# Attention row sums taken from a 65th value column, and value loads reordered

## The diff under test

The value tiles `VW` and the block-diagonal global values `VG` get a 65th column: ones, so that the value matmuls also give each row's sum of exps. The exps of the local units no longer accumulate row sums; VectorE reads them from PSUM, behind a wait for the value matmuls. The global unit keeps the accumulated sum. The even pair's global blocks and six of the eight second-window tiles are asked for one unit sooner, and the even pair's loads are six DMAs where there were four.

```diff
-    VW, at = place(at, "v_windows", [P, 2, 2, 2, QT, D], F32)
-    VG, at = place(at, "v_global_blocks", [P, 2, QT, D], F32)
+    VW, at = place(at, "v_windows", [P, 2, 2, 2, QT, DS], F32)
+    VG, at = place(at, "v_global_blocks", [P, 2, QT, DS], F32)
...
-    V_DMAS = 4
+    V_DMAS = (6, 4)
...
+            def load_v_ahead(j, first=False):
+                if not first:
+                    sp.wait_ge(s_O, STEPS * j - 3)
+                tiles = second_windows(j, 0).rearrange("(h m p) d -> h p m d", h=2, p=P)
+                for h in range(2):
+                    sp.dma_start(VW[:, 0, 1, h, 0:QT - 1, 0:D], tiles[h, :, 0:QT - 1, :]).then_inc(s_v[0], 16)
...
             def load_v(j, z, first=False, last=False):
                 i = 2 * j + z
                 two = bass.ds(2 * i, 2)
                 if not first:
                     sp.wait_ge(s_O, STEPS * j if z else STEPS * j - 2)
+                if z == 0:
+                    sp.dma_start(VW[:, 0, 1, :, QT - 1, 0:D],
+                                 second_windows(j, 0).rearrange("(h m p) d -> m p h d", h=2, p=P)[QT - 1, :, :, :]
+                                 ).then_inc(s_v[0], 16)
...
+                if z == 0:
+                    return
...
                 for z in range(2):
                     first_job_piece(2 * j + z, z, w1[0, bass.ds(j * P, P), z * PC:(z + 1) * PC])
                     load_qk(2 * j + (z + 2), z)
+                load_v_ahead(j)
                 for z in range(2):
                     load_v(j, z)
...
+            def load_blocks(j, z, first=False):
+                i = 2 * j + z
+                if not first:
+                    pool.wait_ge(s_O, STEPS * j if z else STEPS * j - 3)
                 for n in range(QT):
-                    pool.dma_start(VG[n * SG:(n + 1) * SG, z, n, :],
+                    pool.dma_start(VG[n * SG:(n + 1) * SG, z, n, 0:D],
...
             for j in range(1, DUOS):
+                load_blocks(j, 0)
                 for r in (0, 1, 3, 4):
                     pack_px(j, r)
                     if r < 2:
                         load_vg(j, r)
+                    if r == 1:
+                        load_blocks(j, 1)
...
                         a = act.activation(sm[:, t, :], sm[:, t, :], ACT.Exp, bias=nb[:, z, c, t:t + 1],
-                                           scale=SCALE, accum_out=rs[:, z, c, t:t + 1])
+                                           scale=SCALE)
...
-                dve.wait_ge(s_exp, n + 1)
-                dve.tensor_scalar(rse[:, z, c, 0:w], rs[:, z, c, 0:w], 1e-9, None, ALU.add).then_inc(s_re, 1)
+                blocks = bank(O_B, QT * DS).rearrange("p (n d) -> p n d", d=DS)
+                if r == GLOBAL:
+                    dve.wait_ge(s_exp, n + 1)
+                    sums = rs[:, z, c, 0:1]
+                else:
+                    dve.wait_ge(s_O, n + 1)
+                    sums = blocks[:, :, D:DS].rearrange("p n o -> p (n o)")
+                dve.tensor_scalar(rse[:, z, c, 0:w], sums, 1e-9, None, ALU.add).then_inc(s_re, 1)
...
+            dve.memset(VW[:, :, :, :, :, D:DS], 1.0).then_inc(s_v1, 1)
+            dve.memset(VG[:, :, :, D:DS], 0.0).then_inc(s_v1, 1)
+            dve.wait_ge(s_v1, 2)
+            for n in range(QT):
+                dve.memset(VG[n * SG:(n + 1) * SG, :, n, D:DS], 1.0).then_inc(s_v1, 1)
...
-                    pe.matmul(bank(O_B, QT * D), PG[:, par, :], VG[:, z, :, :].rearrange("p n d -> p (n d)"),
+                    pe.matmul(bank(O_B, QT * DS), PG[:, par, :], VG[:, z, :, :].rearrange("p n d -> p (n d)"),
                               start=True, stop=False)
                     for n2 in range(QT):
                         t, h = divmod(n2, 2)
                         for u in range(2):
-                            m = pe.matmul(bank(O_B)[u * QU:(u + 1) * QU, n2 * D:(n2 + 1) * D],
+                            m = pe.matmul(bank(O_B)[u * QU:(u + 1) * QU, n2 * DS:(n2 + 1) * DS],
```

More of the change, by code:

```diff
@@ L41, in local_global_attention_moe_elu @@
     KEYS = SG + LOC
+    DS = D + 1
     GK = SL + SG
@@ L297, in local_global_attention_moe_elu @@
         s_v = [sem(f"v_in{z}") for z in range(2)]
+        s_v1 = sem("v_ones_ready")
         s_vg = [sem(f"v_global_in{z}") for z in range(2)]
@@ L385, in _, with second_windows @@
             v_rows = v_n.rearrange("h s d -> (h s) d")
+            def second_windows(j, z):
+                start = 2 * SL * (2 * j + z) + WINDOW
+                return v_rows[start:start + 2 * SL, :] if isinstance(j, int) else v_rows[bass.ds(start, 2 * SL), :]
+            def load_v_ahead(j, first=False):
[4 more added lines that the diff above has]
+                    sp.dma_start(VW[:, 0, 1, h, 0:QT - 1, 0:D], tiles[h, :, 0:QT - 1, :]).then_inc(s_v[0], 16)
             def load_v(j, z, first=False, last=False):
@@ L391, in load_v @@
                     sp.wait_ge(s_O, STEPS * j if z else STEPS * j - 2)
-                sp.dma_start(VW[SG:P, z, 0, :, 0, :],
+                if z == 0:
+                    sp.dma_start(VW[:, 0, 1, :, QT - 1, 0:D],
+                                 second_windows(j, 0).rearrange("(h m p) d -> m p h d", h=2, p=P)[QT - 1, :, :, :]
+                                 ).then_inc(s_v[0], 16)
+                sp.dma_start(VW[SG:P, z, 0, :, 0, 0:D],
                              v_n[two, 0:P - WINDOW, :].rearrange("h s d -> s h d")).then_inc(s_v[z], 16)
                 for h in range(2):
-                    sp.dma_start(VW[:, z, 0, h, 1:QT, :],
+                    sp.dma_start(VW[:, z, 0, h, 1:QT, 0:D],
                                  v_n[bass.ds(2 * i + h, 1), P - WINDOW:SL - WINDOW, :].rearrange(
                                      "o (m p) d -> p (o m) d", p=P)).then_inc(s_v[z], 16)
-                windows = VW[:, z, 1, :, :, :].rearrange("p h m d -> p (h m) d")
+                if z == 0:
+                    return
+                windows = VW[:, z, 1, :, :, 0:D].rearrange("p h m d -> p (h m) d")
                 start = 2 * SL * i + WINDOW
-                if last and z == 1:
+                if last:
                     end = 2 * SL * (i + 1)
@@ L416, in _ @@
             load_global_rows(sp, qgr, qg_p, 0, 0)
+            load_v_ahead(0, first=True)
             load_v(0, 0, first=True)
@@ L438, in _ @@
                 first_job_piece(n, z, w2[0, (n - HALF) * P:(n - HALF + 1) * P, :])
+                if z == 0:
+                    load_v_ahead(DUOS - 1)
                 load_v(DUOS - 1, z, last=z == 1)
@@ L517, in _ @@
         def _(pool):
-            nc.gpsimd.memset(VG[:, :, :, :], 0.0).then_inc(s_vz, 1)
+            nc.gpsimd.memset(VG[:, :, :, 0:D], 0.0).then_inc(s_vz, 1)
             nc.gpsimd.memset(ident[:, :], 0.0).then_inc(s_steps, 1)
@@ L539, in load_vg @@
             def load_vg(j, z, first=False):
-                i = 2 * j + z
-                two = bass.ds(2 * i, 2)
                 if not first:
                     pool.wait_ge(s_O, STEPS * j if z else STEPS * j - 2)
-                pool.dma_start(VW[0:SG, z, 0, :, 0, :], vg_p[:, two, :]).then_inc(s_vg[z], 16)
+                two = bass.ds(4 * j + 2 * z, 2)
+                pool.dma_start(VW[0:SG, z, 0, :, 0, 0:D], vg_p[:, two, :]).then_inc(s_vg[z], 16)
+            def load_blocks(j, z, first=False):
+                i = 2 * j + z
+                if not first:
+                    pool.wait_ge(s_O, STEPS * j if z else STEPS * j - 3)
                 for n in range(QT):
-                    pool.dma_start(VG[n * SG:(n + 1) * SG, z, n, :],
+                    pool.dma_start(VG[n * SG:(n + 1) * SG, z, n, 0:D],
                                    vg_p[:, bass.ds(2 * i + n % 2, 1), :].rearrange("s o d -> s (o d)")
@@ L557, in _ @@
             for z in range(2):
+                load_blocks(0, z, first=True)
                 load_vg(0, z, first=True)
@@ L936, in attn_out @@
                     dst = dst.rearrange("p (t h d) -> p t h d", t=2, d=D)[:, :, 0:2, :]
-                    dve.tensor_tensor(dst, bank(O_B, QT * D).rearrange("p (t h d) -> p t h d", t=2, h=2),
+                    dve.tensor_tensor(dst, blocks[:, :, 0:D].rearrange("p (t h) d -> p t h d", t=2),
                                       ri[:, z, c, :].rearrange("p (t h) -> p t h", t=2).unsqueeze(3).to_broadcast(
@@ L1350, in attn_O @@
                 if r % 3 == 0 or r == GLOBAL:
-                    pe.wait_ge(s_v[1 if r else 0], 16 * V_DMAS * j + 16 * V_DMAS)
+                    pe.wait_ge(s_v[1 if r else 0], 16 * V_DMAS[1 if r else 0] * (j + 1))
                     pe.wait_ge(s_vg[1 if r else 0], 16 * VG_DMAS * j + 16 * VG_DMAS)
@@ L1354, in attn_O @@
                     pe.wait_ge(s_ve, 16)
+                if isinstance(j, int) and j == 0 and r == 0:
+                    pe.wait_ge(s_v1, 2 + QT)
                 pe.wait_ge(s_P1c, n + 1)
@@ L1377, in attn_O @@
                             m = pe.matmul(bank(O_B)[g * SG:(g + 1) * SG, 0:D], probs[:, g * SG:(g + 1) * SG],
```

(2 more changed lines are left out.)

## The computation

```python
def sm(s):
    s = s - np.max(s, axis=-1, keepdims=True)
    e = np.exp(s)
    return e / (np.sum(e, axis=-1, keepdims=True) + 1e-09)
...
s_g = scale * np.matmul(q_g, k_all.transpose(0, 1, 3, 2))
out_g = np.matmul(sm(s_g), v_all)
s_ll = np.where(np.abs(pos[:, None] - pos[None, :]) <= 32, scale * q_l @ k_l.T, -1e9)
s_lg = scale * np.matmul(q_l, k_g.transpose(0, 1, 3, 2))
out_l = np.matmul(sm(concat([s_lg, s_ll])), np.concatenate([v_g, v_l], axis=2))
```

## Where the time went without the edit

| | before |
|---|---|
| time, median of 3 | 827.12 us |
| the profiled execution: time, span | 827.3 us, 825.4 us |
| granted TensorE clock, mean | 0.988 |
| TensorE matmul busy | 784.8 us (95%) |
| VectorE busy | 431.5 us (52%) |
| ScalarE busy | 406.0 us (49%) |
| 94 to 110 us: TensorE, VectorE, ScalarE busy of 16 us | 15.27, 11.22, 15.38 us |
| one pass of the loop, from one copy of the global unit's transposes to the next (108.97, 124.73) | 15.76 us |

### One profiled run, no edit

How to read it: one execution, slowest core, us unless ns; L and a number is a source line. 1 busy time by engine, 2 the same in 40 slices (tenths; PEclk the granted TensorE clock), 3 DMA queues, 4 the chain that set the end, 5 groups by cost and what they waited for, 6 DMA issues and landing times.

```text
span 825.4 us, 17136 instructions
## 1 busy us (share of the span) xinstructions
PE 784.8 (95%) x5117; PEld 648.7 (79%) x5118; DVE 431.5 (52%) x1137; ACT 406.0 (49%) x942; POOL 123.8 (15%) x248
## 2 busy tenths in 40 slices
PE   4999999988999999999989999999999999999994
PEld 3766776667888888878878898888899888889993
DVE  2667678677584564584276553444344343443441
ACT  5889998344254554574265544333333343334332
POOL 8334544201111111101100001000100100001001
PEclk9999999999999999999999999999999999999998
DMA  7677774571172672785164010001101100101010
GB/s 191 162 169 183 178 165 147 201 297 47 52 242 84 208 241 90 241 280 203 38 214 156 14 39 39 1 14 39 52 1 32 46 13 1 31 22 52 0 26 38
DMA packets 106205, 87.62 MB, mean 106 GB/s; under 512 B 75508, under 2 KB 77044, under 8 KB 106164
## 3 DMA queue, kind: packets, MB, share of 16 engines
q1 hardware_dynamic: 94212, 67.89, 28.2%
q0 software_dynamic: 8112, 17.57, 6.0%
q10 hardware_dynamic: 3840, 1.62, 0.8%
HBM read 71.59 MB, written 15.20 MB: 105 GB/s over the span
## 4 chain that ended last, share of the span: by engine, by line
PE 85%; ACT 4%; DVE 3%; issue 2%; POOL 2%; DMA 1%; SPq 1%; ACTq 1%; POOLq 0%; DVEq 0%
PE ps L1625 23%; PE ps L1615 22%; PE ps L1514 12%; PE ps L1537 12%; PE ps L1526 2%; PE ps L1366 2%; PE ps L1289 2%; PE ps L1332 1%; PE ps L1312 1%; PE ps L1361 1%; PE ps L1594 1%; PE ps L1496 1%; PE ps L1418 1%; ACT scores L702 1%; ACT weights_hi L712 1%
## 5 line engine op out<-in xcount | busy, mean ns | idle before, releaser
L858 ACT ACTIVATE h_relu<-ps 128x384 f32<-128x384 f32 (+1 forms) x80 | 42.7, 534 | 164.2 <-DVE h_min L1261 160.2
L1615 PE MATMUL ps<-x2T_hi,weights_hi 128*128 128x384 f32 (+1 forms) x320 | 114.9, 359 | 0.8 <-ACT h_relu L858 0.7
L1615 PE MATMUL ps<-x2T_hi,weights_lo 128*128 128x384 f32 (+1 forms) x320 | 114.5, 358 | 0.0
L1615 PE MATMUL ps<-x2T_lo,weights_hi 128*128 128x384 f32 (+1 forms) x320 | 114.2, 357 | 0.0
L1625 PE MATMUL ps<-weights_hi,elu_hi 128*128 128x512 f32 x272 | 108.2, 398 | 0.6 <-DVE weights_lo L947 0.6
L1625 PE MATMUL ps<-weights_hi,elu_lo 128*128 128x512 f32 x272 | 106.6, 392 | 0.0
L1625 PE MATMUL ps<-weights_lo,elu_hi 128*128 128x512 f32 x272 | 106.4, 391 | 0.0
L1265 DVE SCALAR_TENSOR_TENSOR h_relu<-h_min,h_relu 128x384 f32<-128x384 f32 (+1 forms) x80 | 49.0, 612 | 90.7 <-ACT h_min L859 90.7
L1261 DVE TENSOR_SCALAR h_min<-ps 128x384 f32<-128x384 f32 (+1 forms) x80 | 48.7, 608 | 72.5 <-PE ps L1615 72.5
L1268 DVE TENSOR_TENSOR elu_lo<-h_relu,elu_hi 128x384 fp32r<-128x384 f32 (+1 forms) x80 | 49.0, 612 | 50.7 <-ACT elu_hi L861 50.7
L861 ACT ACTIVATE elu_hi<-h_relu 128x384 fp32r<-128x384 f32 (+1 forms) x80 | 45.4, 568 | 54.3 <-DVE h_relu L1265 54.3
(11 more groups left out here) (260 smaller groups left out, 1455.9 us busy)
## 6 DMA issues: line engine op xcount, KB each, us to landing
stage_a<-in_moe_w SPq DMA_DIRECT2D x64, 256.0 KB, 3.8
stage_b<-in_moe_w SPq DMA_DIRECT2D x48, 256.0 KB, 5.0
y_sorted<-y_row POOLq DMA_DIRECT2D x20, 256.0 KB, 2.5
x_rows<-x_tiles SPq DMA_DIRECT2D x4, 1024.0 KB
expert_raw<-in_moe_w SPq DMA_DIRECT2D x4, 1024.0 KB, 8.7
q_rows<-in_q_l SPq DMA_DIRECT2D x30, 128.0 KB, 2.7
v_windows<-in_v_l SPq DMA_DIRECT2D x15, 256.0 KB, 3.3
k_rows<-in_k_l SPq DMA_DIRECT2D x28, 128.0 KB, 2.7
```

Source lines behind the costliest of these rows:

```text
L858: act.activation(rl[:, f % 2, 0:w], bank(U_B[f % 2], w), ACT.Relu).then_inc(s_rl, 1)
L1615: a = pe.matmul(bank(U_B[f % 2], w), wt[:, k * F2 + f * P:k * F2 + (f + 1) * P], x[:, k, 0:w], start=(k == 0 and x is x2h[z] and wt is wh) ...
```

## Expected

TensorE, nearly always issuing, was taken to bound the attention loop, with ScalarE as full. A net 0.1 to 0.3 us more a pass, times seven or so passes, gave 1 to 2 us more: 829.0 us, range 822 to 834.

## Timing with the edit

The kernel now needs 0.67% more time.

The changed kernel takes 832.1 us (median of 4, 830.96 to 833.28) where the kernel before took 826.68 us beside it: a ratio of 1.0067, 95% interval 1.0043 to 1.0091. It is slower by 0.67%. The profiled execution has a span of 829.4 us, 4.0 us over that of before.

The account below looks back on a forecast made before the run.

Parts of the forecast that it names:

- the prediction's mechanism: Attention loop: VectorE's later output delays the maxima and so two score steps a pass; slower was given 0.44.
- there is no wait for value loads in this stretch: Attention loop's chain of waits: no wait for value loads found, so asking for them sooner gains little.
- the add and the reciprocal move behind the value matmuls: VectorE, each ordinary unit: both (159 and 178 ns) now stand between value matmuls' end and scaled output, about 0.5 us.
- two score steps a pass start 0.4 to 0.5 us late: Units that also split a weight piece: VectorE has no room, so TensorE's next scores start 0.4 to 0.5 us later.
- TensorE's wait of 0.71 us for ScalarE: Before unit 4's transposes, once a pass, for ScalarE's late copy: at most these 0.71 us come back.
- the first late score step: Just before ScalarE's 0.71 us wait: eats most of that gain, net gain about 0.3 us; the second loses 0.4 or more.
- ScalarE would be relieved of 3.0 us a pass: Four exps of each ordinary unit: 16 accumulator reads a pass at 190 ns go, 3.0 us of ScalarE.
- The sum of 0.1 to 0.3 us more a pass: Attention loop: net of the recovered wait, late score steps and wider columns; over seven or so passes, 1 to 2 us.
- wider matmuls: Value matmuls, about 4 us a pass: one added column in 64 costs about 0.06 us a pass.

## Looking back

### Why the prediction held, and where it did not

The prediction forecast 829.0 us, slower by 1.9 us, range 822 to 834, and gave slower a chance of 0.44. The time is 832.1 us, where the kernel before took 826.68 beside it: slower by 5.4. The direction came true, but not by the prediction's mechanism, and the main cause was not in it.

**The main cause.** The changed kernel loses about 0.7 us in each pass of the attention loop (15.76 to 16.48 us in the pass read step by step), because TensorE waits for the even pair's value loads (4.5 us in all in passes 2 to 6, none there before). These loads stand last in SyncE's in-order list, behind a weight piece whose issue waits for VectorE's split of an earlier piece, and VectorE does that split right behind a scaled output. So there is a ring: value matmuls, output, split, the list of loads, the last landing, value matmuls of the next pass. The change lengthens it twice: the split ends 0.34 us later because the output ahead of it does, and two more loads put the last one's issue 1.19 us back, of which 0.43 came back as that load is smaller (96 KB, before 256). Before, the ring had 0.47 us to spare. Issuing that one weight piece behind the value loads took the wait away, and the changed kernel then took 824.73 us, beside 825.10 us for the kernel before with the same move. Each half alone also costs: 0.27% (0.07 to 0.47) with the row sums from the 65th column and the loads of before, 0.45% (0.24 to 0.67) with the new loads, 64 columns and the accumulated sums. Their sum, 0.72%, is that of the whole (0.67%) within its interval. In the trace with the loads alone, two thirds of the delay come from the first loop pass and its low clock, and a third from the ring.

**The step that failed: there is no wait for value loads in this stretch, so asking for them sooner gains little, and the loads were put at nothing.** It is true that the loop before did not wait for them, but the last one landed 0.80 us ahead of its use, 0.47 us more than the least, and the prediction did not ask what it was issued behind. Nor were they asked sooner: the stage, q and k loads stand ahead of them in the list, SyncE reached the even pair's "early" tiles at 103.12 us, 5.8 us after the unit that frees them ended at 97.35 (before, it reached the first of the even pair's value loads 5.4 us after that unit), and the last of the part that is not early was issued 1.2 us later than before relative to the split. The Trainium skill, in "Perfetto Trace Analysis", section "DMA Optimizations", says that splitting DMAs may let the work complete sooner where the DMA engines are idle, and that where issuing is the bottleneck, it may help to balance it across the engines that can issue. The trace of the changed kernel shows the condition of the second: from 99.11 to 106.4 us SyncE issues one load after another, with gaps of at most 0.3 us; no run here moved a load to another engine. Of the first it shows the price: 2 more loads cost 1.19 us in the list, and the smaller last one gave 0.43 back.

**That the add and the reciprocal move behind the value matmuls, for about 0.5 us, was right in kind and too large.** The output began 0.56 us after the value matmuls where it had begun 0.2 us after them; to the end of the split that is 0.34 us more.

**That two score steps a pass start 0.4 to 0.5 us late was right in kind, and mis-sized.** In the changed kernel as it is, one of them waits 0.21 us. With the weight piece behind the value loads both are seen, at 0.26 and 0.27 us. The output is only 0.34 us later, and the scores had a little room: before, the maxima's last read ended at 121.93, and TensorE, busy with its value matmuls, took up the scores at 122.08.

```profile
121.85 0.08 DVE L898 DVE_READ_ACCUMULATOR2_ANT row_max<- 128x1 f32 x1
```

**That TensorE's wait of 0.71 us for ScalarE goes, and the first late score step eats most of it, held in its first half.** The wait is gone from the changed kernel; the late step takes 0.26 us and not 0.4. That ScalarE would be relieved of 3.0 us a pass did not: the reads of 190 ns overlapped their exps. Exps started 0.41 us apart before; four now take 1.37 us, the last of them 0.42, so 0.32 us apart. That is 0.09 us each, 1.5 us a pass. In the stretch from 94 to 110 us of the changed kernel with the weight piece issued later, ScalarE's busy time is 14.03 us, against 15.40 in the kernel before with the same move.

**The sum of 0.1 to 0.3 us more a pass** was near for what it counted, and a little high: 0.5 us of new waits for 0.7 of old, and some 0.2 that go to wider matmuls and restarts together, which no run takes apart, came to 0.0 (15.74 us a pass against 15.80 with the weight piece moved in both). What the prediction counted makes the kernel no slower; the 0.7 us a pass are the ring's, which it didn't count. So it was luck that the direction was right, and the time fell into the range by the room left upwards.

### What to carry to other kernels

A load that nobody waits for may have only tenths of a microsecond to spare: before delaying an engine's result or adding DMAs to a list, follow each load back to what stands ahead of it in its issuer's in-order list, and to what those wait for. One entry that waits on compute makes everything behind it wait too; put it behind the loads that are needed first. "Asked one unit sooner" by its semaphore is not asked sooner if the list only reaches it later, and the entries of a split load delay the last of them.

### What the runs showed of the hardware

- The accumulator read of a 128x160 exp, 190 ns in the trace, cost ScalarE only about 0.09 us of spacing (0.41 to 0.32 us).
- The first value matmuls took a little longer after a wait: the pair at L1406 0.68 us in the timeline, 0.60 otherwise. The chain of waits shows 0.68 and 0.44, but there the pair that didn't wait is counted only from the end of the work ahead of it (at 96.29, where the timeline has its start at 96.12).
- In the trace with the loads alone, TensorE's first value matmul of the first loop pass waited 2.02 us for a load, and the granted clock behind it was 0.60 from 42 to 44 us and 0.77 from 44 to 48 us, then 1.0: between its two levels (1.2 and 2.4 GHz) on average. The scores right behind took 1.26 us where they take 0.78. From there to the global unit's transposes it took 4.62 us (3.18 before). In the trace of the whole change TensorE waited 1.87 us at the same place, the granted clock was 1.0 from 42 to 48 us, and the pair took 0.68 us as after the other waits. This was seen once and not followed up:

```profile
42.00:44.00 2.00, 1.41 (x8) 0.79 (x10) 0.08 (x1) 2.00 (x9) 0.19 (x1) 0.60 0.94 213
44.00:48.00 4.00, 4.00 (x48) 3.28 (x46) 1.66 (x11) 0.23 (x2) 0.10 (x1) 0.77 0.83 205
```

The columns of these rows are the stretch, its us, busy us and instructions of TensorE matmul, weight load, VectorE, ScalarE and GpSimd, the granted clock, the share of the DMA engines, and GB/s.
